# The weights of the ELU layer, mixed and split once in the experts stage and read back from DRAM by each group

## What was changed

In the experts stage the 8 groups' weights are loaded once; GpSimd makes the four sums of each (into a tile of their own, in_sums) and the low parts of all seven blocks, ScalarE the high parts, and SyncE writes both to a DRAM tensor (kept, 1.84 MB a group: 2 x 128 x 1792 words of 4 bytes). In the ELU layer each group of both passes reads its ready parts back, two DMAs of 0.92 MB in place of two of 0.26 MB, issued when TensorE has finished the last product of the group two before it. VectorE makes no sums of weights any more, and no out_low; GpSimd makes every out_low. The order of SyncE's loads in the experts and projection stages is written out, with the writes between them: the loads of the last column tile of w_out come behind load_in(0) and load_in(1), and these behind the last write. In the first tail, VectorE's mixing for the second pass moves ahead. The calls of in_high, in_sums and out_low in the ELU groups are removed in parts of the diff that are left out here.

```diff
@@ -858,16 +858,18 @@
 
         y = place("y", [P, KD, B * S], at_x)
         mix_hi = place("mix_hi", [P, 7, 2, BLOCK], at_xl, FP32R)
+        at_mix = nc.sbuf_base
         mix_lo = sb("mix_lo", [P, 7, 2, BLOCK], FP32R)
         g_sb = place("g_sb", [P, 2, BLOCK], at_xl + word * 14 * BLOCK)
 
-        in_raw = [sb("in_raw0", [P, 8, 2 * P]), place("in_raw1", [P, 8, 2 * P], at_e)]
-        half = word * EXPERTS * DM
-        in_h = [(sb("in_ah0", [P, 3, 2 * P], FP32R), sb("in_sh0", [P, 4, 2 * P], FP32R)),
-                (place("in_ah1", [P, 3, 2 * P], at_wl + half, FP32R), place("in_sh1", [P, 4, 2 * P], at_raw + half, FP32R))]
-        in_l = [(sb("in_al0", [P, 3, 2 * P], FP32R), sb("in_sl0", [P, 4, 2 * P], FP32R)),
-                (place("in_al1", [P, 3, 2 * P], at_wl + half + word * 6 * P, FP32R),
-                 place("in_sl1", [P, 4, 2 * P], at_wh + half, FP32R))]
+        in_raw = [sb(f"in_raw{j}", [P, 4, 2 * P]) for j in range(2)]
+        in_h = [sb("in_h0", [P, 7, 2 * P], FP32R), place("in_h1", [P, 7, 2 * P], at_e, FP32R)]
+        in_l = [sb("in_l0", [P, 7, 2 * P], FP32R), place("in_l1", [P, 7, 2 * P], at_mix + word * 14 * BLOCK, FP32R)]
+        size7 = word * 14 * P
+        made_h = [in_h[0], place("made_h1", [P, 7, 2 * P], at_mix, FP32R)]
+        made_l = [in_l[0], place("made_l1", [P, 7, 2 * P], at_mix + size7, FP32R)]
+        in_sums = place("in_sums", [P, 4, 2 * P], at_mix + 2 * size7)
+        kept = nc.dram_tensor("kept_in", (GROUPS, 2, P, 14 * P), FP32, kind="Internal").ap()
         homes = (at_raw, at_wh, at_wl)
         out_raw = [place(f"out_raw{i}", [P, DM], at) for i, at in enumerate(homes)]
         out_h = [place(f"out_h{i}", [P, DM], at + word * DM, FP32R) for i, at in enumerate(homes)]
...
@@ -964,20 +964,39 @@
             eng.wait_ge(out_copied[1], k)
 
         def sync(sp):
+            def load_raw(g):
+
+                if g >= 2:
+                    sp.wait_ge(in_lo, 2 * (g - 1))
+                for i, f in ((0, 1), (2, 0)):
+                    n = 2 * g + f
+                    sp.dma_start(in_raw[g % 2][:, i:i + 2, :].rearrange("p a (t n) -> p (a t) n", n=P),
+                                 w_in[:, n * P:(n + 1) * P].rearrange("(t p) n -> p t n", p=P)
+                                 ).then_inc(raw_loaded[g % 2], 16)
+
+            def keep(g):
+
+                sp.wait_ge(in_lo, 2 * (g + 1))
+                for i, x in enumerate((made_h, made_l)):
+                    sp.dma_start(kept[g, i, :, :], x[g % 2][:].rearrange("p a n -> p (a n)").bitcast(FP32)
+                                 ).then_inc(in_kept[g % 2], 16)
+
             def load_in(q):
 
-                if q >= 2:
-                    sp.wait_ge(in_lo, 2 * (q - 1))
-                for i, f in ((0, 1), (2, 0)):
-                    n = 2 * (q % GROUPS) + f
-                    sp.dma_start(in_raw[q % 2][:, i:i + 2, :].rearrange("p a (t n) -> p (a t) n", n=P),
-                                 w_in[:, n * P:(n + 1) * P].rearrange("(t p) n -> p t n", p=P)
+                g = q % GROUPS
+                if q < 2:
+                    sp.wait_ge(in_kept[0], 32 * GROUPS // 2)
+                    sp.wait_ge(in_kept[1], 32 * GROUPS // 2)
+                else:
+                    sp.wait_ge(p4_ready, q - 1)
+                for i, x in enumerate((in_h, in_l)):
+                    sp.dma_start(x[q % 2][:].rearrange("p a n -> p (a n)").bitcast(FP32), kept[g, i, :, :]
                                  ).then_inc(in_loaded[q % 2], 16)
 
             def load_out(r):
 
                 if r >= TILES_W:
-                    out_lo_done(sp, r - TILES_W)
+                    sp.wait_ge(out_lo, r - TILES_W + 1)
                 n = RESULT[r % STEPS_R][0]
                 sp.dma_start(out_raw[r % TILES_W][:], w_out2[n * P:(n + 1) * P, :]).then_inc(out_loaded[r % TILES_W], 16)
 
...
                     sp.dma_start(raw[:, m % 2, x * DM:(x + 1) * DM].rearrange("p (t n) -> p t n", n=P),
                                  w[:, m * P:(m + 1) * P].rearrange("(t p) n -> p t n", p=P)
                                  ).then_inc(w_loaded[m % 2], 16)
-            for m in range(KD):
+
+            def load_project(m):
+
                 sp.wait_ge(w_ready, M1 - 1 if m < 2 else W2_AT + m - 1)
                 sp.dma_start(raw[:, 0, m % 2 * F1:(m % 2 + 1) * F1].rearrange("p (t n) -> p t n", n=P),
                              w_out[:, m * P:(m + 1) * P].rearrange("(t p) n -> p t n", p=P)
                              ).then_inc(f_loaded[m % 2], 16)
-                if m == 1:
-                    sp.wait_ge(hl_done, 3)
-                    load_in(0)
-                    sp.wait_ge(hl_done, UNITS)
-                    load_in(1)
+
+            load_experts(2)
+            sp.wait_ge(xl_done, HEADS)
+            sp.wait_ge(hl_done, 1)
+            load_raw(0)
+            load_raw(1)
+            load_experts(3)
+            keep(0)
+            load_raw(2)
+            load_experts(4)
+            keep(1)
+            load_raw(3)
+            load_experts(5)
+            keep(2)
+            load_raw(4)
+            keep(3)
+            load_raw(5)
+            load_project(0)
+            load_project(1)
+            keep(4)
+            load_raw(6)
+            keep(5)
+            load_raw(7)
+            keep(6)
+            keep(7)
+            load_project(2)
+            sp.wait_ge(hl_done, UNITS)
+            load_in(0)
+            load_in(1)
+            load_project(3)
             sp.wait_ge(y_ready, KD * CHUNKS)
             for r in range(2):
                 load_out(r)
@@ -1010,10 +1057,10 @@
             for p in range(B):
                 for g in range(GROUPS):
                     q = p * GROUPS + g
+                    for r in (2 * g + 2, 2 * g + 3):
+                        load_out(p * STEPS_R + r)
                     if q + 2 < B * GROUPS:
                         load_in(q + 2)
-                    for r in (2 * g + 2, 2 * g + 3):
-                        load_out(p * STEPS_R + r)
                 for r in range(2 * GROUPS + 2, STEPS_R):
                     load_out(p * STEPS_R + r)
                     if r == FIRST_B + 8:
...
+
+                pool.wait_ge(raw_loaded[g % 2], 32 * (g // 2 + 1))
+                a21, a22, a11, a12 = [in_raw[g % 2][:, i, :] for i in range(4)]
+                s4, s1, s2, s3 = [in_sums[:, i, :] for i in range(4)]
+                if g >= 1:
+                    pool.wait_ge(in_lo, 2 * g)
+                pool.tensor_tensor(s1, a21, a22, ALU.add).then_inc(in_sum, 1)
+                pool.tensor_tensor(s3, a11, a21, ALU.subtract).then_inc(in_sum, 1)
+                pool.wait_ge(in_sum, 4 * g + 1)
+                pool.tensor_tensor(s2, s1, a11, ALU.subtract).then_inc(in_sum, 1)
+                pool.wait_ge(in_sum, 4 * g + 3)
+                pool.tensor_tensor(s4, a12, s2, ALU.subtract).then_inc(in_sum, 1)
+
+            def in_low(g):
+
+                pool.wait_ge(in_hi, 2 * g + 1)
+                pool.tensor_tensor(made_l[g % 2][:, 0:3, :], in_raw[g % 2][:, 1:4, :],
+                                   made_h[g % 2][:, 0:3, :].bitcast(FP32), ALU.subtract).then_inc(in_lo, 1)
+                pool.wait_ge(in_hi, 2 * g + 2)
+                pool.tensor_tensor(made_l[g % 2][:, 3:7, :], in_sums[:],
+                                   made_h[g % 2][:, 3:7, :].bitcast(FP32), ALU.subtract).then_inc(in_lo, 1)
 
             def out_low(r):
 
                 pool.wait_ge(out_hi, r + 1)
                 pool.tensor_tensor(out_l[r % TILES_W][:], out_raw[r % TILES_W][:],
-                                   out_h[r % TILES_W][:].bitcast(FP32), ALU.subtract).then_inc(out_lo[0], 1)
-
-            for m in range(2, M1):
+                                   out_h[r % TILES_W][:].bitcast(FP32), ALU.subtract).then_inc(out_lo, 1)
+
+            def experts_low(m):
+
                 split_lo(m + 1, m % 2, 0, EXPERTS * DM)
-            for m in range(KD):
+
+            def project_low(m):
+
                 split_lo(W2_AT + m + 1, 0, m % 2 * F1, F1)
+
+            in_add(0)
+            experts_low(2)
             in_low(0)
+            in_add(1)
+            experts_low(3)
             in_low(1)
-            for p in range(B):
-                for g in range(GROUPS):
-                    q = p * GROUPS + g
-                    if g and q + 1 < B * GROUPS:
-                        in_low(q + 1)
-                    out_low(p * STEPS_R + 2 * g)
-                for r in range(2 * GROUPS, STEPS_R, 2):
-                    out_low(p * STEPS_R + r)
-                    if p == 0 and r == 2 * GROUPS + 8:
-                        in_low(GROUPS + 1)
+            in_add(2)
+            in_low(2)
+            in_add(3)
+            experts_low(4)
+            in_low(3)
+            in_add(4)
+            experts_low(5)
+            in_low(4)
+            in_add(5)
+            in_low(5)
+            in_add(6)
+            project_low(0)
+            in_low(6)
+            in_add(7)
```

(85 more changed lines are left out.)

## The program it belongs to

```python
x = attention(q, k, v, proj)                      # B 2, H 8, S 768, D 64 -> (1536, 512)
h = np.maximum(np.maximum(x @ w1, x @ w2), x @ w3)    # w1, w2, w3: (512, 768)
y = h @ w_out                                         # w_out: (768, 512)
h = y @ w_in                                          # w_in: (512, 2048)
g = np.where(h > 0.0, h, np.exp(np.minimum(h, 0.0)) - 1.0)
return g @ w_out2                                     # w_out2: (2048, 512)
```

## Baseline

| | |
|---|---|
| time, median of 3 | 812.77 us (812.49 to 816.34) |
| time of the profiled execution | 812.73 us, its span 810.9 us |
| busy in the span | TensorE 733.6 us (90%), VectorE 513.0 (63%), ScalarE 451.6 (56%), GpSimd 359.3 (44%) |
| chain that ended last | TensorE 46%, VectorE 21%, ScalarE 19%, issue 8% |
| moved by DMA | 62.48 MB, mean 77 GB/s |

### Profiler output for the unedited kernel

How to read it: one execution, slowest core, us unless ns; L and a number is a source line. 1 busy time by engine, 2 the same in 40 slices (tenths; PEclk the granted TensorE clock), 3 DMA queues, 4 the chain that set the end, 5 groups by cost and what they waited for, 6 DMA issues and landing times.

```text
span 810.9 us, 10341 instructions
## 1 busy us (share of the span) xinstructions
PE 733.6 (90%) x3565; PEld 643.3 (79%) x3565; DVE 513.0 (63%) x793; ACT 451.6 (56%) x903; POOL 359.3 (44%) x299
## 2 busy tenths in 40 slices
PE   6899999999998999999999988887789887788898
PEld 5689999999987888888888877776777776677776
DVE  6768898898888542222222267788777378777621
ACT  3588998998999722121213355554555454555532
POOL 5477888888888811111001502343223433223221
PEclk8899999999999999999999998999889998999999
DMA  6736636646630201120002031111303332211133
GB/s 138 159 86 138 146 83 135 133 99 135 159 74 1 78 1 39 40 63 2 1 1 65 1 117 52 53 53 53 100 29 120 117 101 69 88 52 27 52 104 118
DMA packets 72604, 62.48 MB, mean 77 GB/s; under 512 B 29016, under 2 KB 60456, under 8 KB 72552
## 3 DMA queue, kind: packets, MB, share of 16 engines
q1 hardware_dynamic: 70696, 61.42, 29.2%
q10 hardware_dynamic: 1856, 0.40, 0.3%
HBM read 39.86 MB, written 3.15 MB: 53 GB/s over the span
## 4 chain that ended last, share of the span: by engine, by line
PE 46%; DVE 21%; ACT 19%; issue 8%; POOL 3%; DMA 2%; SPq 1%; ACTq 0%; DVEq 0%; POOLq 0%
PE banks L783 8%; PE banks L785 8%; PE banks L784 8%; ACT probs L398 5%; DVE in_raw L1251 4%; ACT p_hi L399 4%; DVE g_sb L1267 3%; DVE in_raw L1250 3%; PE banks L1404 2%; PE banks L692 2%; PE banks L1405 2%; PE banks L1406 2%; ACT sums L1110 2%; DVE in_raw L1253 2%; PE banks L663 2%
## 5 line engine op out<-in xcount | busy, mean ns | idle before, releaser
L332 POOL TENSOR_TENSOR p_lo<-probs,p_hi 128x384 fp32r<-128x384 f32 x192 | 198.2, 1051 | 54.5 <-ACT p_hi L399 53.9
L534 DVE TENSOR_REDUCE half_max<-banks 128x1 f32<-128x384 f32 x192 | 99.7, 547 | 29.4 <-PE banks L663 28.5
L398 ACT ACTIVATE probs<-banks 128x384 f32<-128x384 f32 x192 | 95.0, 495 | 28.1 <-PE banks L678 21.8
L1037 POOL TENSOR_TENSOR in_al<-in_raw,in_ah 128x768 fp32r<-128x768 f32 x16 | 30.0, 1873 | 149.3 <-ACT in_ah L1097 149.3
L399 ACT ACTIVATE p_hi<-banks 128x384 fp32r<-128x384 f32 x192 | 95.1, 495 | 0.0
L783 PE MATMUL banks<-xh,wh 128*128 128x512 f32 x216 | 84.3, 390 | 0.2 <-DVE total L605 0.2
L784 PE MATMUL banks<-xl,wh 128*128 128x512 f32 x216 | 84.2, 390 | 0.0
L785 PE MATMUL banks<-xh,wl 128*128 128x512 f32 x216 | 84.2, 390 | 0.0
L783 PE MATMUL banks<-mix_hi,in_ah 128*128 128x384 f32 x96 | 41.3, 430 | 46.9 <-DVE sums L1329 44.5
L1030 POOL TENSOR_TENSOR wl<-raw,wh 128x1536 fp32r<-128x1536 f32 (+1 forms) x8 | 21.5, 2682 | 139.2 <-ACT wh L1065 139.2
L1110 ACT ACTIVATE sums<-sums 128x384 f32<-128x384 f32 x48 | 25.2, 525 | 102.5 <-DVE sums L1329 74.2
(11 more groups left out here) (164 smaller groups left out, 2007.8 us busy)
## 6 DMA issues: line engine op xcount, KB each, us to landing
out_raw<-in_moe_w_out SPq DMA_DIRECT2D x60, 256.0 KB, 2.8
operands<-wh SPq DMA_DIRECT2D x36, 384.0 KB, 7.0
in_raw<-in_moe_w_in SPq DMA_DIRECT2D x32, 256.0 KB, 3.9
raw<-in_moe_w SPq DMA_DIRECT2D x18, 256.0 KB, 3.5
wl<-wh SPq DMA_DIRECT2D x9, 384.0 KB, 6.8
v_raw<-in_v SPq DMA_DIRECT2D x16, 192.0 KB, 2.5
out_dram<-out_sb SPq DMA_DIRECT2D x12, 256.0 KB, 2.1
q_raw<-in_q SPq DMA_DIRECT2D x15, 192.0 KB, 3.5
```

Source lines behind the costliest of these rows:

```text
L332: pool.tensor_tensor(p_lo[:, at, :], probs[:, step % RING, :], p_hi[:, at, :].bitcast(FP32), ALU.subtract).then_inc(pl_done, 1)
L398: act.activation(probs[:, step % RING, :], scores, ACT.Exp, scale=SCALE)
L534: dve.tensor_reduce(half_max[:, m % 2, n // 2, n % 2:n % 2 + 1], bank[:, 0:HALF], AX.X, ALU.max).then_inc(mx_read, 1)
```

## On the chip

Change in run time: -9.4%.

The kernel after the change takes 737.93 us (median; 737.39 to 738.97), against 814.55 us for the kernel before in the same runs. The ratio is 0.9062, with a 95% interval of 0.9031 to 0.9092: 9.4% faster. In the profiled executions the span went from 810.9 to 737.2 us, 73.7 us less.

What follows compares the result with a forecast made beforehand. The ELU groups were taken as bound by a ring through VectorE and ScalarE, not by TensorE; 812.8 us, less 60 (14 groups x 4.3), plus 3 in the projection, gave 756 us, range 741 to 772.

Steps and rivals of the forecast that it cites:

- a ring: In the ELU groups, waits through VectorE and ScalarE set a group's 16.9 us, 5.8 us of it sums of weights.
- TensorE would become the limit: In the ELU groups after the change, TensorE's estimated 11.1 us of matmuls bind a group.
- the ring would take about 10 us: In the ELU groups, the VectorE and ScalarE chain's length without VectorE's sums and out_low and ScalarE's 1.9 us of rounding.
- the group after the change: One ELU group was expected to take 12.6 us, from an estimated 11.1 us of TensorE work plus idle gaps.
- bubbles: Idle gaps of TensorE left by the ring in each ELU group, included in the expected 12.6 us.
- the 14 groups that were counted: ELU groups that make sums while the layer runs, each expected to give 4.3 us, 60 us in all.
- the projection's 3 us: In the projection, ScalarE blocks while the last w_out tile queues behind 3.7 MB of reads, costing TensorE 3 us.
- The traffic: In the ELU groups, reading 1.84 MB a group at 312 GB/s takes 6 us plus latency, inside a group.
- the rival: Kept parts move well under 100 GB/s, groups wait over 20 us, projection stalls: about 860 us; chance of slower 0.04.

## Review

### Why the prediction missed its range

**The direction and the cause were right, one term of the sum was not.** The prediction said that the ELU groups were bound by a ring (a closed chain of waits through VectorE and ScalarE, passed once a group), lengthened by weight sums that run beside GpSimd's subtractions, and that TensorE would become the limit. The kernel went from 814.55 to 737.93 us; 756 was predicted with a range of 741 to 772, so the time lies 18 us below the forecast and 3 us below the range.

**The main cause** of the gain is that GpSimd's subtractions of weights no longer run beside VectorE in the ELU groups. VectorE's operations with both inputs in SBUF do not end until GpSimd's running operation ends, so VectorE lost GpSimd's time. In the kernel before, VectorE's four sums of 128x256 took 1.96, 2.62, 1.48 and 0.43 us. The first three end 0.28 to 0.29 us after GpSimd's three operations. VectorE, then GpSimd, in one group:

```profile
560.65 1.96 DVE L1250 TENSOR_TENSOR in_raw<-in_raw 128x256 f32<-128x256 f32 x1
562.54 2.62 DVE L1251 TENSOR_TENSOR in_raw<-in_raw 128x256 f32<-128x256 f32 x1
565.08 1.48 DVE L1253 TENSOR_TENSOR in_raw<-in_raw 128x256 f32<-128x256 f32 x1
566.59 0.43 DVE L1255 TENSOR_TENSOR in_raw<-in_raw 128x256 f32<-128x256 f32 x1
```
```profile
560.49 1.84 POOL L1037 TENSOR_TENSOR in_al<-in_raw,in_ah 128x768 fp32r<-128x768 f32 x1 [11.14 <-ACT in_ah L1097]
562.28 2.59 POOL L1037 TENSOR_TENSOR in_sl<-in_raw,in_sh 128x1024 fp32r<-128x1024 f32 x1
564.83 1.44 POOL L1043 TENSOR_TENSOR out_l<-out_raw,out_h 128x512 fp32r<-128x512 f32 x1
```

With only GpSimd's two weight subtractions cut to 8 columns they took 0.42 us each, a group (the steady time from one group's start to the next) fell from 16.9 to 13.22 us, and the kernel from 813.31 to 766.94 us. That one cut, with all of VectorE's work in place, gives about 46 of the 77 us. The reverse cut, of the sums to 8 columns with GpSimd's work whole, gave 1.06 us a group (800.3 us), with additions over 8 columns that took up to 2.33 us.

The kernel before shows both sides without any cut. In its first group GpSimd runs nothing beside the sums: each takes 0.42 or 0.43 us, and the group 13.9 us. The seventh group of pass 2 makes no sums, and there GpSimd's 2.40 us subtraction stretches VectorE's out_low from 0.68 to 2.81 us; that group took 14.56 us. So dropping the sums whole, with GpSimd's subtractions left in place, is worth 2.4 us of a group.

```profile
480.86 0.42 DVE L1250 TENSOR_TENSOR in_raw<-in_raw 128x256 f32<-128x256 f32 x1 [2.06 <-DMA in_raw<-in_moe_w_in]
...
750.85 2.81 DVE L1260 TENSOR_TENSOR out_l<-out_raw,out_h 128x512 fp32r<-128x512 f32 x1 [1.70 <-ACT out_h L1105]
```
```profile
750.71 2.40 POOL L1037 TENSOR_TENSOR in_sl<-in_raw,in_sh 128x1024 fp32r<-128x1024 f32 x1
```

An operation that reads PSUM was not stretched: in the kernel after, VectorE's first ELU result of a group, one input of which is in PSUM, takes 0.55 us from 526.84 us while GpSimd works on out_low from 524.84 to 527.39.

```profile
526.84 0.55 DVE L1325 SCALAR_TENSOR_TENSOR g_sb<-sums,banks 128x384 f32<-128x384 f32 x1 [1.53 <-ACT sums L1196]
```
```profile
524.84 2.55 POOL L1106 TENSOR_TENSOR out_l<-out_raw,out_h 128x512 fp32r<-128x512 f32 x2 [8.94 <-ACT out_h L1186]
```

The Trainium skill, on the page "SBUF — State Buffer" in the section "Who interferes with whom", says the same: a VectorE instruction with two SBUF inputs contends with a GpSimd instruction that reads SBUF, and one with at most one SBUF input, outside the 2-port modes, does not. The Trainium skill's summary on that page (section "Summary: rules for kernel authors") adds that the second one to issue is blocked until the first has finished. The traces agree: the additions of 8 columns end within 0.05 us of GpSimd's operation, the tile with an input in PSUM takes its usual 0.55 us, and GpSimd had started first each time.

**The rest of a group took two more engines' work.** With the sums cut as well a group was 13.11 us; with out_low off VectorE too, 12.76 us; and with ScalarE's rounding of the weights cut instead of that, 12.16 us. Only in the kernel after the change, with all of them gone, does a group fall to TensorE's 11.6 us. The prediction's step that without the sums and one out_low "the ring would take about 10 us" does not hold as it was argued. About 10 us is what is left of 16.9 when VectorE's sums (6.5 us) and its out_low (0.7 us) are subtracted. With just these as good as gone, and GpSimd's subtractions with them, a group took 12.76 us: VectorE stood idle 2.15 us for ScalarE's exponential, which comes behind ScalarE's 1.9 us of rounding. That rounding had run beside the long sums and came to light once they were short. The change takes that rounding away too, so the conclusion, that TensorE becomes the limit, still held. How long the ring is with all of this gone no run shows, as TensorE's 11.6 us bind first.

**The term that was mis-sized is the group after the change.** TensorE's work was estimated at 11.1 us for 42 matmuls of 384 columns and 18 of 512, and 1.5 us were added for bubbles (idle gaps of TensorE that the ring would leave), 12.6 in all. Measured are 11.6 us, and the bubbles are almost nil: from 488.37 to 557.75 us, six groups, TensorE was busy 68.22 of 69.38 us, so it stood idle 0.2 us a group. The wait that makes them in the kernel before is for the addition of products (L1329) that VectorE makes behind the weight sums, out_low and the first ELU result: it cost TensorE 44.5 us in 15 waits, and does not appear in the list of TensorE's waits after. An estimate 0.5 us too low and an allowance 1.5 us too high make 1.0 us a group, 14 us for the 14 groups that were counted. The other differences leave about 2 us. All 14 groups were priced at 16.9 us, but the first of each pass took 13.9 and 14.0 us and gave only 2.7 and 2.0 us instead of 5.3, which is 6 us less. The group without sums gave 2.9 us, the tail of pass 1 about 2 us, and the projection's 3 us were not lost, together 8 us more.

```profile
PE banks L783 <- DVE sums L1329: 44.5, 15, 3.3
```
```profile
PE banks L1454 <- POOL out_l L1106: 3.3, 3, 1.4
PE banks L783 <- ACT sums L1260: 1.6, 2, 0.8
PE banks L783 <- DVE sums L1378: 1.1, 2, 0.6
```

(The first list is of TensorE's waits from 440 us on before, its longest entry; the second is the whole list after. Columns: total us, times, longest.)

**The projection's 3 us were not lost.** The prediction had ScalarE blocked while the last w_out tile queued behind 3.7 MB of reads, and TensorE losing 3 us by it. ScalarE was blocked, for 3.38 us, but TensorE works in the other PSUM bank meanwhile and was busy 49.00 of the 49 us from 428 to 477; the ELU layer's first product was copied out 0.3 us later than before (477.1 against 476.8). Here are ScalarE's lines of it after the change.

```profile
450.85 0.60 ACT L1241 ACTIVATE y<-banks 128x512 f32<-128x512 f32 x1 [3.48 <-PE banks L785]
454.82 0.85 ACT L1146 ACTIVATE wh<-raw 128x768 fp32r<-128x768 f32 x1 [3.38 <-DMA raw<-in_moe_w_out]
455.57 0.58 ACT L1241 ACTIVATE y<-banks 128x512 f32<-128x512 f32 x1
```

The copy at 455.57 would have come at about 454.9 without that wait, when its product was ready: a step for a step is 4.1 us, so the blocked time fell almost wholly into time in which ScalarE would have waited for TensorE anyway.

**The last group of pass 1 was not priced apart.** It and the tail behind it gave 7.5 us. That group still made sums for the second pass and had its 16.9 us too, which accounts for about 5 of the 7.5. The rest, about 2 us, was not taken apart by a run; it fits with shorter waits of TensorE for out_low (4.2 us before and 1.8 after from the start of that group to the start of pass 2).

**The traffic was priced well, and the rival did not come.** The prediction's strongest way to a slower kernel was writes and reads of the kept parts at under 100 GB/s. While the last group's 1.84 MB were written and the first reads began, the DMA engines were busy 0.83 of the time at 279 GB/s, and in the groups 0.65 of it at 237 GB/s, so 237 / 0.65 = 365 GB/s when busy, against the 312 that was derived for the kernel before. Half of the reads of 0.92 MB landed within 4.6 us (high parts) and 6.5 us (low parts) of their issue, where the prediction had 6 us plus latency for the pair. No wait of TensorE for a read of the kept parts appears in the list above.

### What to carry to other kernels

Before pricing VectorE work on a chain, look at what GpSimd does in the same microseconds: if the end times of the two coincide, the cost belongs to GpSimd's operation, and moving, shortening or shifting that one is what pays. Moving one VectorE operation to GpSimd while the two work side by side can cost time: with every out_low on GpSimd and nothing else changed, a sum of VectorE went from 0.43 to 1.37 us, a group from 16.94 to 17.28 us, and the kernel took 0.5% more, over half of it in the last group and tail of pass 1. When a ring is shortened until another engine binds, take the new limit from that engine's own work and add bubbles only for waits that remain; and take a ring apart engine by engine, since work that ran beside the removed piece comes to light next.

### What the runs showed of the hardware

A VectorE addition with both inputs in SBUF over 8 columns took 0.15 us alone and 1.20, 1.71 and 2.33 us beside GpSimd operations of 1.27, 1.84 and 2.40 us, ending 0.03 us after them. Additions over 256 columns, 0.42 us alone, ended 0.28 to 0.29 us after GpSimd's operation, so most of their time too is GpSimd's. GpSimd itself was little slowed: its 128x1024 subtraction took 2.40 us beside the 8-column additions and 2.59 us beside those of 256 columns.

In a group of the kernel before TensorE's granted clock was 1.00, the higher of its two levels (2.4 GHz), until after TensorE had waited 3.3 us (565.3 to 568.6). It then read 0.50, the lower level (1.2 GHz), with TensorE busy, and 1.00 again from 573 us; a matmul of 384 columns took 0.53 us in place of 0.34. In the kernel after, with no such wait in a group, the clock was 1.00 in the stretches shown. The slow matmuls did not set the length of the group before: the chain of waits from one group's first sum to the next's (560.74 to 577.66 us) holds pieces of VectorE and ScalarE and no matmul. A stretch of it at the lower level (busy us of TensorE, its weight loads, VectorE, ScalarE and GpSimd, then the granted clock, the DMA engines' share and GB/s):

```profile
569.50:572.50 3.00, 3.00 (x11) 3.00 (x11) 2.35 (x5) 1.84 (x5) 0.00 (x0) 0.50 0.50 154
```
